# VectorE turns the keys in 32x32 blocks from the eleventh chunk on

## The edit

From chunk 10 (`TURN`) on, VectorE transposes the keys in blocks of 32x32 straight into `kk_tok`, in two halves of eight instructions: the first behind the mask of the scores, the second in the next iteration. TensorE's key transposes and ScalarE's copy are dropped for these chunks. The values of these chunks go to `bank_t` and `up_ps[1]` instead of `bank_a` and `bank_b`, the state's product goes to the second half of `bank_t` and is placed behind the scores, and the decay scan and the scaling move one iteration later. In all chunks the state's product takes 48 key columns per head instead of 64.

```diff
+BLK = 32
+TURN = 10
-SCAN, SCALE, SCORES, VALUES, INPUT = -3, -2, 0, 4, 8
+SCAN, SCALE = (-3, -2), (-2, -1)
+SCORES, VALUES, INPUT = 0, 4, 8
...
+        front, behind = slice(0, PAIRS * HD), slice(W // 2, W // 2 + PAIRS * HD)
-        rooms = [Room(banks, up_ps[1], kk[:, :], qq[:, i, :]) for i in range(2)]
+        rooms = [[Room(banks, values, inc, kk[:, :], qq[:, i, :]) for i in range(2)]
+                 for values, inc in ((banks[:2], up_ps[1][:, front]), ((bank_t, up_ps[1]), bank_t[:, behind]))]
...
             def att_scores(s):
-                for odd in range(2):
-                    wait(pe, y_ready[odd], before(s))
+                if s <= TURN:
+                    for odd in range(2):
+                        wait(pe, y_ready[odd], before(s))
...
-            def att_values(s):
+            def att_values(s, it=None):
                 pe.wait_ge(scoreb_ready, s + 1)
+                if s >= TURN:
+                    pe.wait_ge(kktok_ready, s)
+                    pe.wait_ge(state_ready, s)
+                    pe.wait_ge(ghi_ready, it)
...
             def att_state(s, it=None):
                 pe.wait_ge(kktok_ready, s + 1)
                 if it is not None:
-                    pe.wait_ge(ghi_ready, it)
+                    if s >= TURN:
+                        pe.wait_ge(y_ready[0], s + 1)
+                    else:
+                        pe.wait_ge(ghi_ready, it)
...
-                        last = pe.matmul(room.inc[row:row + HP, p, :], kk_tok[:, p, row:row + HP],
+                        last = pe.matmul(room.inc[row:row + HD, p, :], kk_tok[:, p, row:row + HD],
                                          v_in[:, slot, col:col + HD], start=True, stop=True)
...
             def up(it):
-                    pe.wait_ge(state_ready, s + 1)
+                    pe.wait_ge(y_ready[1] if s >= TURN else state_ready, s + 1)
...
                 if (s := chunk_at(it, VALUES)) is not None:
-                    att_values(s)
-                    att_state(s, it)
-                if (s := chunk_at(it, SCORES)) is not None:
-                    att_keys(s)
-                    att_scores(s)
+                    att_values(s, it)
+                    if s < TURN:
+                        att_state(s, it)
+                if (t := chunk_at(it, SCORES)) is not None:
+                    if t < TURN:
+                        att_keys(t)
+                    att_scores(t)
+                if s is not None and s >= TURN:
+                    att_state(s, it)
...
-                if (s := chunk_at(it, SCORES)) is not None:
+                if (s := chunk_at(it, SCORES)) is not None and s < TURN:
                     att_kk_tok(s)
...
             def att_scan(s):
+                if s > TURN:
+                    dve.wait_ge(kktok_ready, s)
...
+            def att_tokens(s, half):
+                dve.wait_ge(inc_done, s)
+                dve.wait_ge(kk_ready, s + 1)
+                for i in range(half * 2, half * 2 + 2):
+                    for j in range(P // BLK):
+                        feats, toks = slice(i * BLK, (i + 1) * BLK), slice(j * BLK, (j + 1) * BLK)
+                        last = dve.transpose(kk_tok[toks, :, feats], room_of(s).kk[feats, :, toks])
+                if half == 1:
+                    last.then_inc(kktok_ready, 1)
...
                     att_keep(s)
                     att_mask(s)
+                    if s >= TURN:
+                        att_tokens(s, 0)
+                if (s := chunk_at(it - 1, SCORES)) is not None and s >= TURN:
+                    att_tokens(s, 1)
```

More of the change, by code:

```diff
@@ L40 @@
 EARLY = 3
+TURN = 10
 def tile_of(s):
     return next(n for n in range(N1) if s < START[n + 1])
-SCAN, SCALE, SCORES, VALUES, INPUT = -3, -2, 0, 4, 8
+SCAN, SCALE = (-3, -2), (-2, -1)
+SCORES, VALUES, INPUT = 0, 4, 8
 def chunk_at(it, step):
-    s, rest = divmod(it - step + 6, 4)
-    return s if rest == 0 and EARLY <= s < CHUNKS else None
+    for s in range(EARLY, CHUNKS):
+        if it == 4 * s - 6 + (step if isinstance(step, int) else step[s >= TURN]):
+            return s
+    return None
 def build(nc, q, k, v, alpha, w1_in, w1_out, w2_in, w2_out, out):
@@ L108, in build, with __init__ @@
         class Room:
-            def __init__(self, banks, inc, kk, qq):
+            def __init__(self, banks, values, inc, kk, qq):
                 self.a, self.b, self.t = (self.pairs(b[:, :]) for b in banks)
-                self.y = [b[:, 0:W // 2].rearrange("p (a t) -> p a t", a=PAIRS // 2) for b in banks[:2]]
+                self.y = [b[:, 0:W // 2].rearrange("p (a t) -> p a t", a=PAIRS // 2) for b in values]
                 self.kk_flat, self.qq_flat = kk, qq
                 self.kk, self.qq = self.pairs(kk), self.pairs(qq)
-                self.inc = inc[:, 0:PAIRS * HD].rearrange("p (a e) -> p a e", a=PAIRS)
+                self.inc = inc.rearrange("p (a e) -> p a e", a=PAIRS)
             @staticmethod
@@ L127, in build @@
         banks = (bank_a, bank_b, bank_t)
-        early = (Room(banks, bank_t, kk[:, :], qq[:, 0, :]),
-                 Room(acc_ps, acc_ps[2], h[:, 0, :], h[:, 1, :]),
-                 Room(banks, bank_t, kk[:, :], qq[:, 0, :]))
-        rooms = [Room(banks, up_ps[1], kk[:, :], qq[:, i, :]) for i in range(2)]
+        front, behind = slice(0, PAIRS * HD), slice(W // 2, W // 2 + PAIRS * HD)
+        early = (Room(banks, banks[:2], bank_t[:, front], kk[:, :], qq[:, 0, :]),
+                 Room(acc_ps, acc_ps[:2], acc_ps[2][:, front], h[:, 0, :], h[:, 1, :]),
+                 Room(banks, banks[:2], bank_t[:, front], kk[:, :], qq[:, 0, :]))
+        rooms = [[Room(banks, values, inc, kk[:, :], qq[:, i, :]) for i in range(2)]
+                 for values, inc in ((banks[:2], up_ps[1][:, front]), ((bank_t, up_ps[1]), bank_t[:, behind]))]
         def room_of(s):
-            return early[s] if s < EARLY else rooms[s % 2]
+            return early[s] if s < EARLY else rooms[s >= TURN][s % 2]
         def y_pairs(s, odd):
```

## The computation

```python
for t in range(S):                       # attention: S = 768, heads of 48
    state = alpha[:, :, t, :, None] * state + einsum('bhd,bhe->bhde', k[:, :, t], v[:, :, t])
    y[:, :, t] = einsum('bhd,bhde->bhe', q[:, :, t], state)
x = y.transpose(0, 2, 1, 3).reshape(B * S, H * D)
h = x @ moe_w_in                         # first layer
x = (h * tanh(softplus(h))) @ moe_w_out
h = maximum(x @ moe2_w_in, 0)            # second layer
out = (h * h) @ moe2_w_out
```

## Where the time went without the edit

| what | value |
|---|---|
| median of 3 runs | 900.63 us (899.54 to 900.84) |
| the profiled execution's own time | 899.95 us |
| its span in the profile | 898.2 us |
| TensorE matmul busy | 886.0 us, 99% of the span |
| VectorE busy | 395.7 us, 44% |
| ScalarE busy | 296.5 us, 33% |
| TensorE's granted clock, in tenths, all 40 slices | 9 (90% or more) |
| chain that ended last | TensorE 96%, VectorE 2%, issue 1%, DMA 1% |

### One profiled run, no edit

The page is one execution under the profiler, slowest core; times in us unless marked ns, Lnnn a source line. Parts: engine busy times, 40 slices in busy tenths (PEclk is TensorE's granted clock), DMA queues, the critical chain, the costliest instruction groups (busy, mean ns, idle before and its releaser), DMA issues.

```text
span 898.2 us, 13295 instructions
## 1 busy us (share of the span) xinstructions
PE 886.0 (99%) x5340; PEld 743.5 (83%) x5340; DVE 395.7 (44%) x690; ACT 296.5 (33%) x595; POOL 2.0 (0%) x11
## 2 busy tenths in 40 slices
PE   6999999999999999999999999999999999999998
PEld 6899988888888888888888888888888888888886
DVE  7986664444444544422233354333343343343332
ACT  3643332223332322322333433322322322322322
POOL 0000000000000000000000000000000000000000
PEclk9999999999999999999999999999999999999999
DMA  7943332212112211104131300200100200000000
GB/s 229 300 142 115 100 90 55 84 56 89 53 57 60 98 54 54 53 10 132 53 124 35 93 31 1 71 0 1 71 1 1 70 1 1 36 0 1 36 1 35
DMA packets 34317, 55.97 MB, mean 62 GB/s; under 512 B 3920, under 2 KB 22608, under 8 KB 34256
## 3 DMA queue, kind: packets, MB, share of 16 engines
q1 hardware_dynamic: 34256, 55.13, 19.1%
HBM read 40.96 MB, written 9.44 MB: 56 GB/s over the span
## 4 chain that ended last, share of the span: by engine, by line
PE 96%; DVE 2%; issue 1%; DMA 1%; SPq 0%; ACT 0%; DVEq 0%
PE acc_ps L418 44%; PE up_ps L400 14%; PE up_ps L401 14%; PE up_ps L402 14%; PE bank_a L343 3%; PE bank_t L333 1%; PE bank_a L370 1%; PE bank_a L363 1%; PE up_ps L383 1%; PE bank_b L370 1%; DVE kk L566 0%; DMA x_new<-y 0%; DMA att_in<-alpha 0%; DVE win_lo L651 0%; DVE qq L589 0%
## 5 line engine op out<-in xcount | busy, mean ns | idle before, releaser
L418 PE MATMUL acc_ps<-g_hi,wout_hi 128*128 128x512 f32 (+1 forms) x624 | 235.2, 377 | 1.0 <-DVE wout_lo L651 1.0
L400 PE MATMUL up_ps<-x_hi,win_hi 128*128 128x512 f32 (+1 forms) x624 | 232.7, 373 | 0.6 <-DVE x_lo L623 0.6
L418 PE MATMUL acc_ps<-g_hi,wout_lo 128*128 128x512 f32 (+1 forms) x624 | 232.7, 373 | 0.0
L418 PE MATMUL acc_ps<-g_lo,wout_hi 128*128 128x512 f32 (+1 forms) x624 | 232.6, 373 | 0.0
L401 PE MATMUL up_ps<-x_lo,win_hi 128*128 128x512 f32 (+1 forms) x624 | 232.6, 373 | 0.0
L402 PE MATMUL up_ps<-x_hi,win_lo 128*128 128x512 f32 (+1 forms) x624 | 232.5, 373 | 0.0
L635 DVE TENSOR_TENSOR g_lo<-h,g_hi 128x512 fp32r<-128x512 f32 (+1 forms) x208 | 134.1, 645 | 109.3 <-ACT g_hi L486 109.2
L629 DVE TENSOR_TENSOR h<-h 128x512 f32<-128x512 f32 x96 | 66.4, 692 | 243.4 <-ACT h L491 243.4
L484 ACT ACTIVATE h<-up_ps 128x512 f32<-128x512 f32 (+1 forms) x112 | 60.0, 536 | 273.4 <-PE up_ps L402 269.8
L491 ACT ACTIVATE h<-up_ps 128x512 f32<-128x512 f32 x96 | 57.4, 598 | 262.9 <-PE up_ps L402 262.9
L418 PEld LDWEIGHTS acc_ps<-g_hi,wout_hi 128*128 128x128 f32 x624 | 117.4, 188 | 24.3 <-DVE wout_lo L651 1.4
(11 more groups left out here) (75 smaller groups left out, 494.2 us busy)
## 6 DMA issues: line engine op xcount, KB each, us to landing
att_in<-alpha SPq DMA_DIRECT2D x24, 258.5 KB, 2.8
att_in<-k SPq DMA_DIRECT2D x24, 256.0 KB, 3.1
att_in<-q SPq DMA_DIRECT2D x24, 256.0 KB, 3.5
stage<-w_in SPq DMA_DIRECT2D x16, 384.0 KB, 5.2
stage<-w_out SPq DMA_DIRECT2D x16, 384.0 KB, 3.8
att_in<-v SPq DMA_DIRECT2D x24, 192.0 KB, 2.7
att_in<-mid_dram SPq DMA_DIRECT2D x6, 768.0 KB, 5.6
mid_dram<-res SPq DMA_DIRECT2D x5, 768.0 KB, 4.0
```

The source lines that it names most:

```text
L400: pe.matmul(bank, win_hi[:, c, w], x_hi[:, c, cols], start=(c == 0), stop=False)
L418: last = pe.matmul(acc_ps[c][:, wide], a, b, start=(m == 0 and i == 0), stop=(m == MT - 1 and i == 2))
```

## Measured

The edit saved 0.78% of the run time.

The changed kernel took 893.24 us (median of 4 runs, 891.94 to 893.78), the kernel before beside it 900.09 us (4 runs): a ratio of 0.9922, 95% interval 0.9904 to 0.9939, which is a gain of 7.0 us (5.5 to 8.6). The profiled execution took 893.33 us, its span is 891.6 us.

What follows compares the result with a forecast made beforehand. The prediction took TensorE to bound every stage of the attention: 900.6 us less 7.0 for the key transposes and 1.7 for the 48 columns gives 891.9 us, range 888.5 to 896.5.

Steps and rivals of the forecast that it cites:

- What leaves TensorE's queue: Key transposes of chunks 10 to 23: up to 0.58 us a chunk, 0.50 taken as part of the hand-over stays; 7.0 us.
- The 48 columns: State's product, all 24 chunks: a quarter less load, at best 0.14 us a chunk, at most 3.4 us; half taken, 1.7.
- VectorE's blocks: Sixteen VectorE transposes a chunk, about 290 ns each, 4.6 us; 9.3 us in a 20 us period, where 14 fits.
- The tightest date: `x_lo` at a tile's first product, now behind eight transposes, keeps about 1 us; this holds for three tiles only.
- The state's product finds ScalarE's copy finished, and the new banks take away the scores' wait: State's product behind the scores finds the copy of `y` finished; new banks remove the scores' wait for it; no size given.
- The way to the other side: At 0.69 us a block transpose, VectorE needs 20.3 us of a 19.4 us period: about 905 us; slower had chance 0.07.

Runs made afterwards that it cites:

- a second set: The changed kernel, unaltered, measured once more beside the kernel before: 892.86 us against 900.58, ratio 0.9910.

## Review

### Why the prediction was right

The forecast was 891.9 us, a gain of 8.7 us, in a range of 888.5 to 896.5. Measured were 893.24 us against 900.09, a gain of 7.0 us, and in a second set 892.86 against 900.58, a gain of 8.1 us by the ratio. The direction and the mechanism held. By the starts of the iterations the gain of the loop itself is 7.79 us, so the forecast was too large by 0.9 us in the loop; the rest of the difference lies ahead of it (last point).

The main cause of the gain: TensorE is busy without a break in the middle of the kernel, and from chunk 10 on the four key transposes of a chunk no longer stand in its queue. With only the turning changed (64 columns kept) the kernel took 894.29 us against 899.82, and the loop gained 5.77 us of the 7.79; with the 48 columns alone it took 898.59 us, and the loop gained 1.98. The two add up to 7.75.

Point by point (a stage is what TensorE does for the attention between `up` and `down` of one iteration: before, the values and the state's product of one chunk, then the key transposes and the scores of the next):

- **What leaves TensorE's queue: forecast 0.50 us for each of fourteen chunks, 7.0 us; measured 5.77 us.** This is the mis-sized term. The 0.58 us between the start of the transposes and the start of the scores did go, but 0.15 us came back in the hand-overs of the new order (from start to start, values to scores 0.53 us, where values to the state's product had taken 0.43; the state's product to the next matmul 0.61, where it had taken 0.56 to the transposes), while 0.08 us had been allowed for. That left 0.44 us, on the mean, for each of thirteen stages. Two stages at the ends gave less still. The first, where the scores of chunk 10 still wait for the copies of the chunk before (0.3 us of idle TensorE there), gained 0.34 us. The last lost 0.35 us with 64 columns (0.25 with 48), a term that the forecast didn't have: behind the last chunk's values there are no scores to put ahead of the state's product, so it waits for ScalarE's copy of `y` out of the same bank, which the trace has from 401.60 to 401.98. The timeline of the changed kernel there, TensorE's and ScalarE's copy:

```profile
401.38 0.61 PE L388 MATMUL up_ps<-score,att_in 128*48 128x128 f32 x8
401.60 0.38 ACT L496 ACTIVATE y<-bank_t 112x256 f32<-112x256 f32 x1
402.12 0.56 PE L404 MATMUL bank_t<-att_in,kk_tok 128*48 128x48 f32 x16
402.62 0.50 PE L439 MATMUL acc_ps<-g_hi,wout_hi 128*128 128x512 f32 x1
```

  The state's product starts 0.74 us behind the start of the values' last group, where 0.44 us were enough in the kernel before (408.25 to 408.69). That it is this copy is read from the code and these rows; no run left the wait out.
- **The 48 columns: forecast 1.7 us, half of the most that they could bring; measured 1.98 us,** 0.094 us for each of the 21 chunks in the loop. The half had no row behind it, so that it came near is luck. In the prologue, where TensorE waits for VectorE, no gain of theirs shows: the loop's first product starts 0.13 us ahead of before with the columns alone, and as much ahead with 64 columns and the new order.
- **VectorE's blocks: forecast 290 ns each, 4.6 us a chunk, off the path; measured 302 ns, 4.8 us, off the path.** The estimate, drawn from passes of 192 and of 512 elements, was good to 4%. With one transpose a chunk instead of sixteen the loop gained the same 7.79 us. The Trainium skill (VectorE: DVE Perf Modes, The three transpose paths) says that VectorE turns only 32x32 blocks in place of a whole 128x128, and gives 311 ns for a 128x128 of 16-bit values. The trace agrees on the blocks; of 32-bit values one instruction of 302 ns turned four blocks here, 32x128 values, so the sixteen of a chunk come to four for each 128x128.
- **The tightest date, `x_lo` at a tile's first product, was forecast to keep about 1 us.** It kept 1.2 us at all three tiles where the blocks stand ahead of it (1.19 to 1.21); in the rows below it ends at 271.02, and the tile's first product starts at 272.21. The forecast gave no row for its 1 us.

```profile
270.46 0.56 DVE L661 TENSOR_TENSOR x_lo<-x_new,x_hi 128x384 fp32r<-128x384 f32 x1
272.21 0.39 PE L421 MATMUL up_ps<-x_hi,win_hi 128*128 128x512 f32 x1
```

- **The state's product finds ScalarE's copy finished, and the new banks take away the scores' wait: held,** but for the first and the last stage. What the second half is worth was measured: with the transposes merely left out and the old order and banks kept, the scores waited 0.17 us for VectorE's copy of `y` in each of fourteen stages, a stage took 3.70 us in place of 3.61, and the loop gained 4.90 us in place of 5.77.
- **The way to the other side, VectorE becoming the bound at 0.69 us for a transpose, didn't come:** one costs 0.30 us, and VectorE is busy for 70% of the middle stretch.
- **Ahead of the loop no change was forecast.** The profiled execution lost 1.16 us there against that of before, with TensorE's granted clock at 0.50 for about 3 us. That isn't shown to be the change's doing: with the columns alone, with one transpose a chunk, and with the transposes left out, nothing was lost, and the kernel before has a mean granted clock under 1.000 in most of its timed executions (0.996 to 0.999 in 17 of 20, 1.000 in three). At the same mean clock of 0.996 seven executions of the kernel before have a median of 900.78 us, five of the changed kernel one of 893.14: 7.6 us, nearly the loop's 7.79. But all eight timed executions of the changed kernel lie under 1.000, and its two profiled ones both lost about 1 us, so that the change makes the fall likelier can't be ruled out.

### What to carry to other kernels

Where one engine is busy without a break, price an instruction that leaves it by start-to-start distances, and then price the new neighbours as well: here the hand-overs of the new order took 0.05 to 0.10 us more each, and a group that is moved behind another needs that other one in the last round too. An operation moved to a half-idle engine cost nothing here, since its date held, but its old place may have hidden a wait; here the buffers had to move as well, or a fifth of a stage's gain (0.09 of 0.44 us) would have gone to it. To compare two traces, line up the starts of one instruction of each iteration: it splits a gain by stages to hundredths of a microsecond, where whole runs scatter by 1 us.

### What was unexpected of the hardware

- TensorE's granted clock fell from 1.000 to 0.50 for a while in the prologue of four of eight profiled executions, at 14 to 20 us in two and at 21 to 28 us in two. In the first two it cost nothing, since TensorE's waits for VectorE shrank as much (those for `qq` ahead of the scores from 2.7 us in two waits to 1.4 us in one); in the others about 1 us. In the ten timed executions of the kernel with 48 columns alone, the three with a mean clock of 1.000 took 897.51 to 897.97 us, the five with 0.996 took 898.65 to 898.82 us, and the two with 0.998 took 897.75 and 898.53 us. The four executions with a fall are those whose warm-up matmuls ran through fastest (4.74 to 5.20 us against 5.49 to 5.66), after which TensorE stood idle longer before the first scores (1.36 to 1.95 us against 0.92 to 1.06). With eight executions that is a coincidence of rows and not a cause shown; whether a longer warm-up would keep the clock up wasn't tried. The Trainium skill (TensorE: Matmul & The Clock Gate, Part 1) says that the cold start of one kernel varies from run to run. The traces agree on that: in two executions of the changed kernel the warm-up took 5.01 and 4.74 us.
- Sixteen columns fewer in sixteen weight loads brought 0.10 us a stage, 6 ns each, though the median weight load fell from 138 to 125 ns. The Trainium skill (TensorE: Matmul & The Clock Gate, LDWEIGHTS) takes a load's time as its columns divided by 1.2, in ns. The medians agree with it on the difference of 13 ns; sixteen loads would have brought 0.21 us by that, an estimate, and the start-to-start distances show less than half of it in the queue.
